# A mixture of experts whose first expert is chosen, sorted, gathered and loaded during attention

### Which function is being tuned?

```python
# attention: 8 heads of 64; chunks of 32 queries see 8 memory keys and keys from 16 before to 8 after the chunk
x = attention(q, k, v, mem_k, mem_v)                  # (3072, 512)
# mixture of experts: 8 experts of 512 x 1024 x 512
logits = x @ w_gate + modality_bias[modality_id]
e_idx = np.argmax(logits, axis=1)
p = np.exp(logits - logits.max(-1, keepdims=True)); p /= p.sum(-1, keepdims=True) + 1e-09
gate = p[np.arange(N), e_idx]
for e in range(8):
    m = e_idx == e
    y[m] = gate[m, None] * (np.maximum(x[m] @ w1[e], 0.0) @ w2[e])
# rational layer: 512 x 2048 x 512
h = y @ w_in
g = (a[0] + a[1]*h + a[2]*h**2 + a[3]*h**3) / (1 + abs(b[0])*abs(h) + abs(b[1])*h**2 + 1e-6)
out = g @ w_out
```

### What does the change do?

The blocks are cut into five groups, and the first four are ranked while attention goes on. From the counts after 22 blocks the most chosen expert (`estar`) is taken; its first 256 rows fill tiles 0 and 1 from a small sort of those blocks. Its weights are loaded behind the last blocks, and GpSimd rounds and splits its first half. The order of the experts is rotated to begin at `estar`. The forced tile of expert 0 is gone. Gates are no longer sorted with the tokens; they are stored to HBM and fetched for each tile by an indirect DMA. Ranking steps are spread over VectorE (`logits`, `maximal`, `first_maximal`, `ranks`, `positions`), GpSimd (`scale`, `count`, `choose_rank`, `place`, `soon`) and TensorE (`rank_products`). The core of the diff:

```diff
-WARM_AGAIN = (11, 4)
+GROUPS = ((0, 8), (8, 15), (15, 22), (22, 27), (27, NB))
+IN_A = len(GROUPS) - 1
+CHOICE = 2
+SURE = GROUPS[CHOICE][1]
+SOON = 2
+PREPARE, W1_LOADS, W2_LOADS = 5, (26, 26, 27, 27), (28, 28, 29, 29)
+WIN_STEPS = tuple(1 + k * 3 // 2 for k in range(14))
...
-    start[0, 0] = -1
...
@@ SyncE
         for n in range(NB):
             if n + QK_SLOTS < NB:
                 load_qk(n + QK_SLOTS)
             store_x(n)
+            for j in range(PIECES):
+                if n == W1_LOADS[j]:
+                    if j == 0:
+                        sp.wait_ge(estar_done, 1)
+                        first_expert = sp.value_load(estar_tab[0:1, 0:1], min_val=0, max_val=E - 1)
+                    w1_piece(j, first_expert, 0)
+                if n == W2_LOADS[j]:
+                    if j == 0:
+                        sp.wait_ge(win_split, 2 * DC * (WA // WPIECE))
+                    w2_piece(j, first_expert, 0)
...
-        load_w1(0, 0, 0)
-        load_w2(0, 0, 0)
-        sp.wait_ge(load_tab_done, 1)
+        sp.wait_ge(w_rounded[1], FC * D // WSPLIT)
+        sp.wait_ge(gates_out, 1)
+        sp.dma_start(gate_rows.rearrange("(i p) o -> i (p o)", p=QB), gate_t[:, :]).then_inc(gates_stored, 16)
+        sp.wait_ge(sorted_done, 2)
+        sp.wait_ge(load_tab_done, 2)
         n_used = used_experts(sp)
...
@@ GpSimd
+        def count(g):
+            lo, hi = GROUPS[g]
+            pool.wait_ge(onehot_done, g + 1)
+            link(G_.tensor_tensor(added[:, :], carry[:, g, :], onehot[:, lo, :], ALU.add))
...
+        def place(g):
+            lo, hi = GROUPS[g]
+            pool.wait_ge(pos_done, g + 1)
...
+            for i in range(lo, hi):
+                last = G_.tensor_scalar(slot_hot[:, i, :], const("iota_slot", QB), pos_f[:, 1, i:i + 1], None, ALU.is_equal)
+            last.then_inc(hot_done, 1)
...
+        def w1_first(c):
+            for j in range(c * PIECES // 2, (c + 1) * PIECES // 2):
+                pool.wait_ge(w1_in[j], 32)
             cut = (c * WSPLIT, (c + 1) * WSPLIT)
+            G_.tensor_scalar(ring(ring_of, 0, W1_HI, *cut), ring(raw_of, 0, W1_LO, *cut), 1.0, 0.0, ALU.mult, ALU.add).then_inc(w_rounded[0], 1)
+            pool.wait_ge(w_rounded[0], c + 1)
+            for k in range(4):
+                cut = (c * WSPLIT + k * WSPLIT // 4, c * WSPLIT + (k + 1) * WSPLIT // 4)
+                last = G_.tensor_tensor(ring(ring_of, 0, W1_LO, *cut), ring(raw_of, 0, W1_LO, *cut),
+                                        ring(ring_of, 0, W1_HI, *cut).bitcast(F32), ALU.subtract)
+            last.then_inc(w_split[0], 1)
...
+        for n in range(NB):
+            if n in WIN_STEPS:
+                pool.wait_ge(pv_done, n)
+                win_piece(WIN_STEPS.index(n) + 2)
+            if n == PREPARE:
+                prepare()
+            for g in range(IN_A):
+                after = n - GROUPS[g][1]
+                if after == 1:
+                    scale(g)
+                if after == 2 and g != CHOICE + 1:
+                    count(g)
+                if after == 4 and g <= CHOICE:
+                    choose_rank(g)
+                if after == 5:
+                    place(g)
+                if after == 5 and g == CHOICE:
+                    soon()
+            if n == SURE + 6:
+                w1_first(0)
+                count(CHOICE + 1)
...
+        def fetch_gates(u):
+            nc.gpsimd.tensor_copy(tidx[:, :], idx[:, bass.ds(u, 1)]).then_inc(tidx_done, 1)
+            pool.wait_ge(tidx_done, u + 1)
+            settle(pool)
+            pool.indirect_dma_start(gate_col[:, :], None, gate_rows, bass.IndirectOffsetOnAxis(tidx[:, 0:1], 0),
+                                    bounds_check=N - 1, oob_is_err=False).then_inc(gate_in, 16)
+
         def rows_step(u):
             pool.wait_ge(xT_done, u)
             settle(pool)
             gather(u)
             scatter(u - 3)
+            pool.wait_ge(gate_in, 16 * (u - 2))
+            settle(pool)
+            fetch_gates(u - 2)
...
         gather(0)
+        w1_first(1)
+        choose_rank(CHOICE + 1)
+        place(CHOICE + 1)
+        scale(IN_A)
         pool.wait_ge(xT_done, 1)
         gather(1)
...
@@ VectorE
         for n in range(-2, NB):
             if is_block(n + 1):
                 maxima(n + 1, 1)
             if is_block(n):
                 normalise(n)
+            for g in range(IN_A):
+                after = n - GROUPS[g][1]
+                if after == 1:
+                    logits(g)
+                    maximal(g)
+                if after == 2:
+                    first_maximal(g)
+                if after == 4:
+                    ranks(g)
+                if after == 5:
+                    positions(g)
+                if after == 4 and g == CHOICE:
+                    first_expert()
+            if n == SURE + 7:
+                soon_rows()
             if is_block(n + 2):
                 maxima(n + 2, 0)
...
@@ TensorE
+            if n == NB - 1:
+                x_tile(0)
             if is_block(n):
                 x_transposes(n)
             if is_block(n - 1):
                 gate_products(n - 1)
+            for g in range(IN_A):
+                if n == GROUPS[g][1] + 3:
+                    rank_products(g)
+            if n == SURE + 6:
+                pe.wait_ge(soon_tok_done, 2)
+                sort_slots(ps[:, PL, SOON_AT:], 2 * SOON, soon_tok, SURE).then_inc(sorted_done, 1)
...
+        first_up()
+        x_tile(1)
+        h_tile(0)
+        expert_up(1, 0, 0)
+        pe.wait_ge(tile_tok_done, 2)
+        pe.wait_ge(hot_done, IN_A + 1)
+        sort_slots(ps[:, PL, :], 2 * (TCOLS - SOON), tile_tok).then_inc(sorted_done, 1)
+        pe.wait_ge(gates_done, 1)
+        T(ps[0:NB, PX, RANK_AT:RANK_AT + QB], gate[:, :], ident[0:QB, 0:QB]).then_inc(gates_turned, 1)
+        expert_down(0, 0, 0, 0)
+        h_tile(1)
+        expert_down(0, 0, 0, 1, x_tile)
         pe.wait_ge(unit_tab_done, 1)
...
-        run_tiles(pe, 1, 0, tiles, tile_step)
+        run_tiles(pe, 2, 0, tiles, tile_step)
```

More of the change, by code:

```diff
@@ new lines, in sba, with sbb @@
+    def sba(name, shape, dt=F32):
+        return put(st_a, name, shape, dt)
+    def sbb(name, shape, dt=F32):
+        return put(st_b, name, shape, dt)
+    fill_up(st_a, "w1_raw_0")
+    v_in = sba("v_in", [KEYS, V_SLOTS, HEADS, VW])
+    probs = sba("probs", [QB, 2, HH, KEYS])
+    pT = sba("pT", [KEYS, 2, HH, QB])
+    negmax = sba("negmax", [QB, 2, HEADS])
+    rden = sba("rden", [QB, 2, HEADS])
+    fill_up(st_a, "pad_1")
+    fill_up(st_a, "w1_hi_0")
+    x_sb = sba("x_sb", [QB, X_SLOTS, D])
@@ new lines, in attention_moe_rational @@
+    xTg = sba("xTg", [P, 2, DC, QB])
+    masked = sba("masked", [QB, 2, HH, KEYS])
+    fill_up(st_a, "pad_3")
+    win_raw = sba("win_raw", [P, 2, WPIECE])
+    warm_up = sba("warm_up", [P, 512], BF16)
+    fill_up(st_a, "pad_4")
+    slot_hot = sba("slot_hot", [QB, NB, P], BF16)
+    mask = sba("mask", [QB, KINDS, KEYS])
+    before_pb = sba("before_pb", [QB, QB], BF16)
+    onesb = sba("onesb", [QB, QB], BF16)
+    mid = sba("mid", [QB, NB, 2], I32)
+    mbias = sba("mbias", [QB, 2, E])
+    midf = sba("midf", [QB, 2, NB])
@@ new lines, in attention_moe_rational @@
+    bias = sba("bias", [QB, NB, E])
+    first = sba("first", [QB, NB, E])
+    emin = sba("emin", [QB, NB])
+    onehot = sba("onehot", [QB, NB, E], BF16)
+    carry = sba("carry", [QB, len(GROUPS), E], BF16)
+    added = sba("added", [QB, E])
+    rank = sba("rank", [QB, NB + len(GROUPS), E])
+    pos = sba("pos", [QB, NB])
+    lg = sba("lg", [QB, NB, E])
+    lmax = sba("lmax", [QB, NB])
+    fill_up(st_a, "pad_5")
+    fill_up(st_a, "w2_hi_0")
+    cst = sba("cst", [P, CONST_W])
+    wg = sba("wg", [P, DC, E])
@@ new lines, in attention_moe_rational @@
+    lexp = sba("lexp", [QB, NB, E])
+    gate = sba("gate", [QB, NB])
+    gate_t = sba("gate_t", [NB, QB])
+    pos_f = sba("pos_f", [QB, 2, NB])
+    tile_of = sba("tile_of", [QB, NB])
+    tok_parts = sba("tok_parts", [QB, 2, NB], BF16)
+    full = sba("full", [QB, NB])
+    soon_of = sba("soon_of", [QB, NB])
+    soon_hot = sba("soon_hot", [QB, NB, SOON], BF16)
+    soon_tok = sba("soon_tok", [QB, NB, 2, SOON], BF16)
+    soon_sum = sba("soon_sum", [P, SOON])
+    most = sba("most", [QB, 1])
@@ new lines, in attention_moe_rational @@
+    estar = sba("estar", [QB, 1])
+    estar_e = sba("estar_e", [QB, E])
+    estar_tab = sba("estar_tab", [1, 1], I32)
+    order_e = sba("order_e", [QB, E])
+    wrap_e = sba("wrap_e", [QB, E])
+    earlier = sba("earlier", [QB, E, E])
+    at_order = sba("at_order", [1, E, E])
+    fill_up(st_a, "pad_7")
+    sb("before_qk", [P, 3 * D], F32, st_a)
+    qk_in = sb("qk_in", [P, QK_SLOTS, QKW], F32, st_a)
+    st_a.close()
+    for n in range(3):
+        fill_up(st_b, f"pad_b{n}")
+    cmp24 = sbb("cmp24", [QB, E, N // P])
@@ L200, in attention_moe_rational @@
+    tri = sbb("tri", [QB, E, E])
```

(248 more changed lines are left out.)

382 lines of the change are left out of this document (133 added, 249 removed).

### Where does the old version spend its time?

The page is one execution under the profiler, slowest core; times in us unless marked ns, Lnnn a source line. Parts: engine busy times, 40 slices in busy tenths (PEclk is TensorE's granted clock), DMA queues, the critical chain, the costliest instruction groups (busy, mean ns, idle before and its releaser), DMA issues.

```text
span 1073.3 us, 18859 instructions
## 1 busy us (share of the span) xinstructions
PE 1022.4 (95%) x5780; PEld 854.7 (80%) x5782; DVE 735.3 (69%) x1144; ACT 590.7 (55%) x1114; POOL 175.3 (16%) x201
## 2 busy tenths in 40 slices
PE   8999953699999999999889999999999999999998
PEld 6999942588888888888678888888888888888886
DVE  5888876845332222222299998889988988888886
ACT  5888852243432222222186676667666666766764
POOL 3222216422131211211324400000000000000000
PEclk9999975899999999999999999999999999999999
DMA  7878753161511111111510011002001001000101
GB/s 238 274 246 256 227 172 104 62 231 40 194 49 39 41 46 39 46 42 37 208 44 21 1 49 29 0 0 78 0 0 64 14 0 49 10 0 0 40 1 39
DMA packets 35753, 81.30 MB, mean 76 GB/s; under 512 B 5406, under 2 KB 6142, under 8 KB 35712
## 3 DMA queue, kind: packets, MB, share of 16 engines
q1 hardware_dynamic: 30448, 64.52, 18.1%
q0 software_dynamic: 5264, 16.26, 4.5%
HBM read 62.67 MB, written 19.40 MB: 76 GB/s over the span
## 4 chain that ended last, share of the span: by engine, by line
PE 90%; DVE 6%; DMA 1%; issue 1%; ACT 1%; SPq 0%; DVEq 0%; POOL 0%; POOLq 0%; ACTq 0%
PE ps L1453 8%; PE ps L1455 8%; PE ps L1454 8%; PE ps L1441 8%; PE ps L1439 8%; PE ps L1440 8%; PE ps L1366 4%; PE ps L1368 4%; PE ps L1367 4%; PE ps L1345 4%; PE ps L1347 4%; PE ps L1346 4%; PE ps L1254 4%; PE ps L1233 3%; PE ps L1243 2%; PE ps L1355 2%
## 5 line engine op out<-in xcount | busy, mean ns | idle before, releaser
L1453 PE MATMUL ps<-wout_hi,gT_hi 128*128 128x512 f32 x384 | 151.5, 395 | 2.1 <-DVE gT_lo L1157 2.1
L1455 PE MATMUL ps<-wout_hi,gT_lo 128*128 128x512 f32 x384 | 149.7, 390 | 0.0
L1454 PE MATMUL ps<-wout_lo,gT_hi 128*128 128x512 f32 x384 | 149.5, 389 | 0.0
L807 ACT ACTIVATE den<-ps 128x512 f32<-128x512 f32 x96 | 57.5, 599 | 158.8 <-PE ps L1441 158.8
L1439 PE MATMUL ps<-x2T_hi,win_hi 128*128 (+1 forms) x336 | 130.9, 390 | 0.9 <-DVE num L1136 0.9
L1441 PE MATMUL ps<-x2T_hi,win_lo 128*128 (+1 forms) x336 | 130.8, 389 | 0.0
L1440 PE MATMUL ps<-x2T_lo,win_hi 128*128 (+1 forms) x336 | 130.7, 389 | 0.0
L1030 DVE TENSOR_TENSOR xT_lo<-ps,xT_hi 128x512 fp32r<-128x512 f32 x27 | 18.6, 691 | 117.4 <-ACT xT_hi L745 117.4
L1130 DVE TENSOR_TENSOR num<-num,ps 128x512 f32<-128x512 f32 x96 | 65.8, 685 | 44.3 <-ACT num L808 44.0
L752 ACT ACTIVATE hT_hi<-ps 128x512 fp32r<-128x512 f32 x52 | 30.9, 597 | 116.3 <-PE ps L1355 66.1
L758 ACT ACTIVATE h_sb<-ps 128x512 f32<-128x512 f32 x52 | 31.1, 597 | 104.3 <-PE ps L1347 104.3
(11 more groups left out here) (187 smaller groups left out, 2225.6 us busy)
## 6 DMA issues: line engine op xcount, KB each, us to landing
w_raw<-moe_w SPq DMA_DIRECT2D x32, 512.0 KB, 6.0
qk_in<-qk SPq DMA_DIRECT2D x32, 448.0 KB, 5.1
v_in<-v SPq DMA_DIRECT2D x32, 260.0 KB, 3.9
x_rows<-x_sb SPq DMA_DIRECT2D x32, 192.0 KB, 2.6
out<-out_sb SPq DMA_DIRECT2D x24, 256.0 KB, 2.1
x_raw<-y_rows SPq DMA_DIRECT2D x22, 256.0 KB, 2.7
wout_raw<-moe_w_out SPq DMA_DIRECT2D x4, 1024.0 KB, 7.6
win_raw<-moe_w_in POOLq DMA_DIRECT2D x16, 224.0 KB, 5.1
```

Of the source, the lines that this page charges most:

```text
L1453: mm(bank, gT_hi[:, gs, tok], wout_hi[:, f, :], start=f == 0, stop=False, skip_group_check=True)
L1454: mm(bank, gT_hi[:, gs, tok], wout_lo[:, f, :], start=False, stop=False, skip_group_check=True)
L1455: last = mm(bank, gT_lo[:, gs, tok], wout_hi[:, f, :], start=False, stop=f == FD - 1, skip_group_check=True)
```

### How fast was the old version?

| | before |
|---|---|
| median of three runs | 1077.57 us (1076.15 to 1079.44) |
| the profiled execution | 1075.15 us, span 1073.3 us |
| busy share of the span | TensorE 95%, VectorE 69%, ScalarE 55%, GpSimd 16% |
| tiles of the expert stage (high parts of h: 52 evacuations, two for each tile) | 26 |

### Did it help?

The edit hardly moved the run time (+0.48%).

The changed kernel takes 1083.72 us (median of 8 runs, 1081.87 to 1084.82); the kernel before, on the same chip, 1078.43 (8 runs, 1076.05 to 1081.97). The ratio is 1.0048, 95% interval 1.0031 to 1.0064: slower by 0.5%, where 3% faster was forecast. The profiled execution has a span of 1083.0 us against 1073.3, 9.7 more.

The account below looks back on a forecast made before the run. Where the change acts, the prediction saw the kernel bound by a chain, not an engine. It summed 1077.6 - 19 (earlier third tile) - 12 (no forced tile) = 1046 us, range 1032 to 1062 at 8 in 10.

Parts of the forecast that it names:

- The 12 us of a tile that was to vanish: Expert stage: old constants force an empty tile on expert 0; without it 25 tiles remain, 12.25 us less.
- The early start of the expert stage: From attention's end to the third tile: sort, gather and first weights move inside attention; 54 us instead of 73, 19 less.
- the third tile's products would start near 200 us: Expert stage: the third tile's first products start near 200 us instead of near 219.1.
- two terms: Attention about 5 us longer; then 10 first tile's up, 19 remaining sort and second up, 10 first down, 10 tables.
- The way to the other side that was named: Attention: engine handovers cost 1.6 us on each of 24 blocks, adding 38, ending near 1085; slower given 0.05.

### Why was the prediction wrong?

The forecast was 1046 us, the measured time 1083.72, against 1078.43 before: 37.7 us more than forecast. Three things make this up. The main cause is the order of the experts: the new order makes TensorE wait 15.75 us for the third expert's weights, and with the order alone changed the kernel took 17.4 us less. A small tile that shrank moved the last layer's operands, and with the old addresses alone put back the kernel took 8.0 us less. The 12 us of a tile that was to vanish were never there. The early start of the expert stage that was forecast, 19 us, did come, as 19.6 us.

**That the third tile's products would start near 200 us: right.** They started at 199.69, against 219.25 before. Inside this sum two terms missed and cancelled: attention became 8.9 us longer instead of about 5 (its last value products end at 155.2 instead of 146.3), and the steps from there to the third tile took 44.5 us instead of 49. That the sum fits so well is in part luck.

**That a forced, empty tile would vanish, 12 us: wrong.** There are 26 tiles before and after (52 evacuations of the high part of h in both). Counting the reference's choices gives 5, 494, 1145 and 1428 tokens for experts 0, 2, 5 and 7, so 1, 4, 9 and 12 tiles. Expert 0 has five rows, which need a tile whether it is forced or not. The prediction read "about six of eight moves of a tile carried rows" out of 1.56 MB. Five rows moved twice, five full tiles (640 rows) and a last tile of 110 rows are 760 rows of 2 KB, 1.56 MB as well: the sum does not tell an empty tile from one of five rows, and only "empty" saves anything.

**What was left out: which expert comes second.** The prediction saw that the old first expert had one tile, and its sum had no term for what the new order does to the loads of the weights. There is room for the weights of two experts, so the third expert's load can only start when the first expert is finished, and has to hide behind the second. The old order 0, 2, 5, 7 has four tiles in second place. The new one, 7, 0, 2, 5, puts the single tile there, and that hides nothing: TensorE runs a tile's up products before it ends the down products of the tile before, so the single tile's up products had run from 324.15 us on, and when the first expert ended at 336.6 the third expert's products were next in TensorE's program. Their load started at 337.76; the second half of `w1` was rounded by 349.4 and split by 352.0; the first product came at 352.33, after 15.75 us of idle time. The eleven products behind the wait take 4.8 us (352.33 to 357.14), where eleven at their usual pace of 0.2275 us take 2.5: the granted clock from 352.3 to 357.1 us is 0.50, the lower level of 1.2 GHz, and was 1.00 from 320 to 336.5, before the wait. With nothing changed but the order after the first expert (7, 5, 2, 0), the wait was gone and the kernel took 1066.32 us, 17.4 less.

**What was left out: the size of a small tile.** The sum had no term for addresses. The change replaces `gate_tab`, 128 bytes in each partition, with a `gate_col` of 4 bytes, and everything allocated behind it moves by 96 bytes. The up products of the last layer read their stationary operand from `win_hi` or `win_lo` (the high and low parts of most of `w_in`), which did not move, and their moving operand from `x2T` (the layer's transposed input), which did: they take 395 to 398 ns instead of 389. Putting 96 unused bytes behind `gate_col` brought them back to 389 ns and the kernel to 1075.69 us, 8.0 less; 32 unused bytes in the kernel before took it from 1077.7 to 1083.97. (The Trainium skill, "SBUF — State Buffer", Operand start alignment, allows a float32 operand at any multiple of 4 bytes and says that this is about legality and not speed; all placements here are allowed, and these runs add the speed.)

**The way to the other side that was named, held-up attention worth 38 us: it did not decide.** Attention lost 8.9 us: 1.56 before the first block's value products, for a reason that was not followed, 1.4 where TensorE also ranked the first two groups, and 5.95 in the last seven blocks. There TensorE stood still for 1.97 us before 143.17, until GpSimd had made the masks of the early sort, which stand behind 4.07 us of slot masks for seven blocks; the granted clock from 146.3 to 155.2 us was 0.86. Behind attention's last value products TensorE waited another 2.03 us for the first gather, which GpSimd issues after rounding and splitting the first half of `w1` (1.90 and 4.96 us).

With both losses undone the kernel took 1056.28 us, 21.4 below before. The forecast head start of 19 was thus the right size, and its 12 us for the tile were never there.

**What stays open:** between the third tile and the last layer the changed kernel needs 21.3 us more than before (334.9 - 313.6). 15.75 are the wait and 2.3 the slower clock behind it; another 1.7 is the slower clock after the 2.4 us pause before the third tile (ten products from 199.69 to 203.66, 4.0 us instead of 2.3, at a granted clock of 0.57). The last 1.6 were not followed. Which distances between the two operands are slow was not mapped: only the old place (fast), 96 down and 32 up (slow) were run, and why a distance is slow no run shows.

### What carries over to other kernels?

When an order of work is changed, ask for every piece what its load hides behind: with two weight buffers, the piece in second place has to be long enough for the load of the third, and a single tile there hid none of it, so a rare expert must not stand second. When a change adds, drops or resizes a small tile, compare the addresses of the operands of the hot loop before and after, and if groups that the change did not touch get slower in the profile, put the old addresses back with a few unused bytes before looking for any other reason. A total of moved bytes bounds how many rows a tile can hold, but does not show that it holds none.

### What did the runs show that was not expected?

In the last layer the time of a float32 product of 128x128 by 128x512 depended on where its two operands stand relative to each other: 389 ns with `x2T` at its old place against `win_hi` and `win_lo`, 395 to 398 with `x2T` 96 bytes down, 393 to 395 with it 32 bytes up, with the granted clock at full speed. Moving both operands together costs nothing: the products on the tail of `w_in`, which moves with `x2T`, stayed at 389 ns in every placement, and those on `wout` at 389 to 391, or at 394 to 396 for the pair of high parts, as before. Over the last layer 96 bytes are 8.0 us, 0.7% of the kernel, from a line that has nothing to do with that layer.
